# Fewer weight pieces of the first expert requested ahead of its row gathers

## What was changed

Two waits for the gathers' landing trade places. Before, three raw pieces and three low parts of the first expert are requested, and the fourth raw piece waits. Now two raw pieces and one low part are requested, and the second low part waits. The constant also sets how many conversions ScalarE makes before the first rows: two now, with the third and fourth behind the rows' high parts.

```diff
                 for i in range(WCH):
                     n = WCH * k + i
                     slot = n % RAWS
-                    if n == AHEAD_OF_ROWS:
-                        sp.wait_ge(s_xg, 16 * SBN)
                     if n >= RAWS:
                         sp.wait_ge(s_whi, n - RAWS + 1)
...
                         if i == DC:
                             sp.wait_ge(s_y, k - 1)
+                    if n == AHEAD_OF_ROWS - 1:
+                        sp.wait_ge(s_xg, 16 * SBN)
                     cols = slice(1024 * i, 1024 * (i + 1))
                     sp.dma_start(wl[par][:, cols].bitcast(f32),
...
 AHEAD = 4
-AHEAD_OF_ROWS = 3
+AHEAD_OF_ROWS = 2
```

## The program it belongs to

```python
x = _moe_ref(x, w_in, w_out)          # h = x @ w_in; (h * cos(h)) @ w_out
logits = x @ w_gate                   # 2304 x 8
for idx in np.argsort(-logits.flatten()):
    tok, e = (int(idx) // E, int(idx) % E)
    if assigned[tok] >= 0 or counts[e] >= cap:
        continue
    assigned[tok] = e
    counts[e] += 1
...
for e in range(E):
    mask = assigned == e
    h = np.maximum(x[mask] @ w1[e], 0.0)
    out[mask] = h @ w2[e]
```

## Baseline

| | before |
|---|---|
| median of three runs | 841.3 us |
| the profiled execution | 841.67 us |
| its span | 839.9 us |
| TensorE busy | 792.2 us (94%) |
| VectorE busy | 587.8 us (70%) |
| ScalarE busy | 456.7 us (54%) |
| GpSimd busy | 210.2 us (25%) |

### Profiler output for the unedited kernel

The page is one execution under the profiler, slowest core; times in us unless marked ns, Lnnn a source line. Parts: engine busy times, 40 slices in busy tenths (PEclk is TensorE's granted clock), DMA queues, the critical chain, the costliest instruction groups (busy, mean ns, idle before and its releaser), DMA issues. The chain is left out here.

```text
span 839.9 us, 17463 instructions
## 1 busy us (share of the span) xinstructions
PE 792.2 (94%) x6468; PEld 752.3 (90%) x6468; DVE 587.8 (70%) x1486; ACT 456.7 (54%) x1066; POOL 210.2 (25%) x258
## 2 busy tenths in 40 slices
PE   7888899999999999999999999877999999999995
PEld 6666689999999999999999999766999999989995
DVE  5999959768776786776877667577887786763111
ACT  6999967556555555555655555213255354364451
POOL 6561202412331251241233111010111211211211
PEclk9999999999999999999999999968999999999998
DMA  7988724556566456745656543148697797897960
GB/s 238 305 274 249 240 68 151 176 188 237 201 206 217 172 187 218 234 169 189 237 202 200 181 159 121 44 167 287 222 379 272 253 373 246 294 332 238 347 229 28
DMA packets 73870, 183.29 MB, mean 218 GB/s; under 512 B 7056, under 2 KB 26000, under 8 KB 73792
## 3 DMA queue, kind: packets, MB, share of 16 engines
q1 hardware_dynamic: 49648, 96.19, 32.6%
q0 software_dynamic: 24000, 85.73, 30.5%
q10 hardware_dynamic: 144, 0.31, 0.1%
HBM read 134.50 MB, written 47.71 MB: 217 GB/s over the span
## 5 line engine op out<-in xcount | busy, mean ns | idle before, releaser
L872 ACT ACTIVATE d_angle<-d_angle 128x384 f32<-128x384 f32 x96 | 50.4, 525 | 160.4 <-DVE d_angle L780 160.4
L687 PE MATMUL d_x<-d_gh,k_w_hi 128*128 128x384 f32 x384 | 129.6, 338 | 1.8 <-DVE k_logits L814 1.2
L688 PE MATMUL d_x<-d_gl,k_w_hi 128*128 128x384 f32 x384 | 129.1, 336 | 0.0
L689 PE MATMUL d_x<-d_gh,k_w_lo 128*128 128x384 f32 x384 | 129.1, 336 | 0.0
L622 POOL DMA_DIRECT2D w_low<-k_raw x64 | 36.4, 569 | 254.9 <-DVE k_raw L830 254.9
L776 DVE TENSOR_SCALAR d_turns<-d_h 128x384 int32<-128x384 f32 x96 | 53.2, 554 | 66.8 <-PE d_h L668 66.8
L790 DVE TENSOR_TENSOR d_gl<-d_angle,d_gh 128x384 fp32r<-128x384 f32 x96 | 68.6, 714 | 31.9 <-ACT d_gh L881 28.2
L668 PE MATMUL d_h<-k_xh,k_w_hi 128*128 128x384 f32 x384 | 82.7, 337 | 0.5 <-PEq L141 0.5
L668 PE MATMUL d_h<-k_xh,k_w_lo 128*128 128x384 f32 x384 | 82.6, 337 | 0.0
L1542 ACT ACTIVATE k_w_hi<-k_raw 128x1024 fp32r<-128x1024 f32 x64 | 67.5, 1054 | 27.4 <-DMA k_raw<-in_w 27.4
L668 PE MATMUL d_h<-k_xl,k_w_hi 128*128 128x384 f32 x384 | 82.2, 336 | 0.0
(11 more groups left out here) (219 smaller groups left out, 1805.6 us busy)
## 6 DMA issues: line engine op xcount, KB each, us to landing
k_raw<-in_w POOLq DMA_DIRECT2D x64, 512.0 KB, 5.0
w_low<-k_raw POOLq DMA_DIRECT2D x64, 512.0 KB, 3.1
k_raw<-in_w SPq DMA_DIRECT2D x64, 512.0 KB, 6.3
k_w_lo<-w_low SPq DMA_DIRECT2D x64, 512.0 KB, 7.7
a_v<-in_vW SPq DMA_DIRECT2D x16, 384.0 KB, 6.3
x<-k_plain SPq DMA_DIRECT2D x16, 288.0 KB, 5.5
a_k<-in_kT SPq DMA_DIRECT2D x15, 304.0 KB, 5.3
k_raw<-in_w_in POOLq DMA_DIRECT2D x8, 512.0 KB, 6.4
```

Of the source, the lines that this page charges most:

```text
L687: nc.tensor.matmul(out, wh[1][:, w], gh[f % GR][:], start=f == 0, stop=False)
L688: nc.tensor.matmul(out, wh[1][:, w], gl[f % GR][:], start=False, stop=False)
L689: last = nc.tensor.matmul(out, wl[1][:, w], gh[f % GR][:], start=False, stop=f == FC - 1)
L872: nc.scalar.activation(angle[i][:], angle[i][:], ACT.Abs).then_inc(s_abs, 1)
```

## Timing with the edit

Run time stayed within half a per cent, up by 0.35%.

The changed kernel took 845.07 us (median of 8 runs, 844.25 to 845.92), the kernel before beside it 842.42 us (8 runs, 840.39 to 843.94). The ratio is 1.0035 with a 95% interval of 1.0023 to 1.0048: slower, by 2.65 us between the medians, where 840.0 us had been forecast. Of the 5.07 us between forecast and measured time, 1.12 us is that the kernel before itself took 842.42 us here and not 841.3.

A forecast was written before the change was run, and what follows sets the result against it. The expert stage was taken as held by a chain from row numbers through gathers and transposes to the first hidden block, then by TensorE and ranking. Sum: 841.3 - 1.0 - 0.3 = 840.0 us, range 837.9 to 841.9.

The forecast's parts named there:

- The gathers meet an idle chip and land at 568.5 to 570: First expert's gathers: with three weight pieces ahead instead of six, rows land at 568.5 to 570 us, not 571.
- the forecast gain: First hidden block at most 1.04 us earlier, about 1 us arriving at the end, plus 0.3 us for TensorE's clock.
- The three pieces that now come behind the gathers cost nothing that I see: Weights behind the gathers: no cost; second low part needed only with the third hidden block, later pieces had room.
- the prediction's own sentence on the other side: ScalarE held at the fourth raw piece's conversion, first high part and ranking wait: 843.2 us; slower by over 0.3%: 0.05.
- Work that begins earlier may see the clock rise earlier: TensorE, near half clock at 572 to 574 us: could give another 1 to 2 us, counted as 0.3 us.

## Afterwards

### Why the prediction was wrong

**The main cause.** The change moved three weight pieces, 1.5 MB, out of a time in which the transfer engines are otherwise idle (share 0.00 at 562 to 564 us in the changed kernel) to behind the landing of the gathered rows, and the landing did not come earlier: the rows are transposed from 571.23 us, before from 571.12. So everything behind the gathers lands later; the first expert's fifth raw piece is converted at 582.43 us instead of 578.70. ScalarE makes that conversion ahead of a part that VectorE's ranking for the second expert needs, so the rank counts come at 586.54 us instead of 584.73. The dose shows it: three pieces moved give a ratio of 1.0035, five pieces moved 1.0077, although there the rows were transposed 1.2 us earlier; ScalarE's half of the change alone, with the requests left as they were, gives 1.0004.

**"The gathers meet an idle chip and land at 568.5 to 570."** This step failed, and the forecast gain hung on it. I read a busy transfer engine beside a slow landing as the reason for it. In the changed kernel the engines are empty when the gathers start, and still GpSimd's third issue takes 1.71 us (1.70 before), its main burst of data ends at 569.15 us in both kernels, and TensorE starts on the rows 2 us after that. The weights of the kernel before could not hold that last gather: all but 6 of their packets had started by 566 us, and its issue ended at 567.35. What the landing did vary with is a late packet behind the burst: with it the rows began 8.2 us or more after the first gather's issue, without it, in two runs, 7.2 us. Why it comes late is open. The Trainium skill's page "DMA: Bandwidth & Descriptors" says in its section "Queues, rings and completion order" that each transfer engine takes turns between the queues it has work for, packet by packet; by that rule a gather doesn't stand behind megabytes of another queue. The trace agrees for the first gathers: from 564 to 566 us their queue moved 40 packets beside 256 of the weights, and 68 where no weights ran, so they were slowed and not held.

**"The three pieces that now come behind the gathers cost nothing that I see."** Wrong, and in the way that the prediction's own sentence on the other side had described and priced at 843.2 us, against a chance of 0.05 for any slowing by over 0.3%: ScalarE, which works in order, has the conversions of the third, fourth and fifth raw piece ahead of the first two hidden blocks' high parts (the copies of a hidden block that the work behind it needs). These come 2.4 and 2.2 us late (580.76 and 583.39 us against 578.39 and 581.19), and the rank counts of the second expert 1.8 us late (586.54 against 584.73). I had checked when TensorE needs each piece, and not what stands behind each piece's conversion. With the raw pieces requested first behind the gathers, the high parts were back at 578.68 and 581.64 us and the ratio was 1.0016.

**"Work that begins earlier may see the clock rise earlier."** The clock went the other way. With the ranking late, TensorE has less to do from 582 to 586 us (busy 1.51 us, before 2.57), and its clock stands at half of full (1.2 instead of 2.4 GHz) from about 585.0 to 591.8 us; both ends are worked out from granted clocks of 0.76 at 584 to 586 and 0.54 at 590 to 592. The 18 hidden matmuls behind the rank counts take 4.51 us and took 2.48 us before. These are the changed kernel's lines (length, TensorE busy, granted clock, share of the transfer engines, GB/s):

```profile
584.00:586.00 2.00, 0.60 (x5) 0.76 1.02 397
...
590.00:592.00 2.00, 2.00 (x11) 0.54 1.08 370
```

Filler matmuls in that idle time kept the clock at full and brought the ratio from 1.0035 to 1.0011 (0.9999 to 1.0024). The fall isn't the change's alone: it also showed, for about 3.4 us (granted clock 0.78 at 584 to 586, 0.50 at 586 to 588, 0.87 at 588 to 590), in a run with the requests of before.

**What the forecast did not have at all.** The weights now end near 601 us and not near 598. With ScalarE's conversions moved behind the high parts, so that no landing held a high part, the kernel still took 1.0020 times the time before. In the one execution of it that was profiled TensorE, no longer late, waited 1.4 us for the second expert's rows, whose gathers were issued while weights still ran. This suggests that the same lateness costs in one place or the other; that the weights made those rows late is not shown.

**What stays open.** The shares: the four kernels that take away a part of the harm (raw pieces requested first, two later places for ScalarE's conversions, filler matmuls) have ratios of 1.0011 to 1.0020 with intervals that overlap, so how much of the 0.35% is ScalarE's hold and how much the clock is not settled. Why the third gather's issue takes 1.7 us where a later one takes 0.91 us was not tried, nor was a kernel with both the raw pieces first and the conversions moved.

### What to carry to other kernels

Before work is held back to make room for a transfer, find out whether that transfer is held by bandwidth at all: look at when its issues end and when its packets move, to the last one, not at how busy the engines are beside it. Requests made in otherwise idle time cost nothing here; put behind a landing, they pushed back what landed after them. And when a load moves, follow its consumer's engine in order: the harm is often not to what needs the data, but to what stands behind the instruction that waits for it.

### What the runs showed of the hardware

The three gathers (96 rows of 2 KB each) moved as three separate bursts of 0.8 to 1.4 us, each 0.5 to 0.7 us behind the end of its issue, on average 98 to 107 GB/s over 564 to 570 us, where weight pieces reach 370 to 410 GB/s. From the end of the last burst to TensorE's first use it was 2.1 us in the changed kernel (569.15 to 571.23), with a late packet between 570 and 571, and 1.1 us (569.15 to 570.28) in a run without one. The Trainium skill's page "DMA: Bandwidth & Descriptors" says in its section "Anatomy of one DMA — SWDGE (gpsimd) path" that most of a transfer's fixed cost of some 2 us is the receipt of its last write. The wait measured here is not constant, and the longer one goes with the late packet; what the time is spent on no run shows.

That landing varies by itself: with the same three pieces ahead, the rows' transposes began 7.24, 8.20, 8.42, 8.46 and 9.00 us behind the first gather's issue in five profiles. A forecast gain of 1 us on one such landing is within that spread.
